# Loading the second expert's weights after attention instead of during it

**Trace summary.** One profiled execution on the slowest core, in us unless ns is written; L12 is line 12 of the kernel. 1 busy time (PEld: TensorE's weight loads), 2 busy tenths in 40 slices (PEclk: granted clock), 3 DMA queues, 4 the chain that ended last, 5 costly groups with the idle time before them and its releaser, 6 DMA issues.

```text
span 1172.9 us, 19457 instructions
## 1 busy us (share of the span) xinstructions
PE 1120.0 (95%) x6316; PEld 979.7 (84%) x6317; DVE 410.6 (35%) x699; ACT 290.5 (25%) x651; POOL 484.5 (41%) x334
## 2 busy tenths in 40 slices
PE   7999259999999999999999998999999999999998
PEld 6899248888888888888888878999999999999997
DVE  5688542222222222222222234432332422423222
ACT  5788201211211211111111113221121211211211
POOL 6776054188957657483968229510010100100000
PEclk9899669999999999999999999999999999999999
DMA  8898358567533434242534223220020010200000
GB/s 273 261 287 280 101 165 261 172 211 244 180 116 92 132 96 126 86 134 65 157 100 137 89 72 99 73 81 1 1 81 0 19 61 0 80 0 0 27 1 27
DMA packets 61869, 128.74 MB, mean 110 GB/s; under 512 B 12272, under 2 KB 20464, under 8 KB 61840
## 3 DMA queue, kind: packets, MB, share of 16 engines
q0 software_dynamic: 18128, 64.42, 18.4%
q1 hardware_dynamic: 31472, 41.65, 10.7%
q10 hardware_dynamic: 12240, 22.29, 5.8%
HBM read 94.21 MB, written 34.11 MB: 109 GB/s over the span
## 4 chain that ended last, share of the span: by engine, by line
PE 93%; DVE 2%; DMA 2%; ACT 1%; POOL 1%; issue 1%; SPq 0%; ACTq 0%; DVEq 0%; POOLq 0%
PE bank L491 14%; PE bank L493 14%; PE bank L492 14%; PE bank L598 4%; PE bank L600 4%; PE bank L599 4%; PE wide L600 4%; PE wide L598 4%; PE wide L599 4%; PE wide L545 3%; PE wide L616 3%; PE wide L453 3%; PE wide L618 3%; PE wide L617 3%; PE bank L420 2%; PE bank L508 2%
## 5 line engine op out<-in xcount | busy, mean ns | idle before, releaser
L1018 POOL TENSOR_TENSOR wts<-stage,cfs 128x1024 fp32r<-128x1024 f32 x82 | 156.3, 1906 | 140.3 <-PE bank L493 130.0
L1020 POOL TENSOR_TENSOR wts<-stage,wts 128x1024 fp32r<-128x1024 f32 x82 | 196.7, 2399 | 6.4
L787 DVE TENSOR_TENSOR hid<-wide,hid 128x512 fp32r<-128x512 f32 x86 | 59.5, 692 | 266.2 <-ACT hid L919 266.2
L491 PE MATMUL bank<-wts,xin 128*128 x344 | 140.3, 408 | 2.9 <-DVE xin L781 2.9
L491 PE MATMUL bank<-wts,hid 128*128 x344 | 139.5, 406 | 0.4 <-issue 0.4
L919 ACT CAST hid<-wide 128x512 fp32r<-128x512 f32 x86 | 50.5, 587 | 348.0 <-PE wide L545 324.0
L1104 POOL DMA_INDIRECT rest<-ysort,posi x36 | 34.4, 955 | 247.5 <-PE bank L581 237.8
L493 PE MATMUL bank<-wts,xin 128*128 x344 | 136.6, 397 | 0.0
L492 PE MATMUL bank<-wts,xin 128*128 x344 | 136.5, 397 | 0.0
L493 PE MATMUL bank<-wts,hid 128*128 x344 | 135.9, 395 | 0.0
L492 PE MATMUL bank<-wts,hid 128*128 x344 | 135.8, 395 | 0.0
(11 more groups left out here) (122 smaller groups left out, 1884.3 us busy)
## 6 DMA issues: line engine op xcount, KB each, us to landing
stage<-wexp POOLq DMA_DIRECT2D x64, 512.0 KB, 4.1
xsort<-rest SPq DMA_DIRECT2D x43, 256.0 KB, 3.2
ysort<-rest ACTq DMA_DIRECT2D x43, 256.0 KB, 2.1
rest<-xsort ACTq DMA_DIRECT2D x42, 256.0 KB, 2.9
stage<-wffn POOLq DMA_DIRECT2D x18, 512.0 KB, 3.9
arena<-vt SPq DMA_DIRECT2D x24, 260.0 KB, 4.3
arena<-kt SPq DMA_DIRECT2D x24, 256.0 KB, 3.4
arena<-qt SPq DMA_DIRECT2D x24, 192.0 KB, 4.6
```

What stands on the lines that cost most here:

```text
L491: pe.matmul(dst, lhs[:, 0, c, :], w_hi_at, start=first, stop=False)
L787: nc.vector.tensor_tensor(hT[:, 1, cs, :], wide[0][:, half, :].rearrange("p (c i) -> p c i", c=4), hT[:, 0, cs, :].bitcast(F32), ALU.subtr ...
L1018: nc.gpsimd.tensor_tensor(hi, stage[u][:], cvec(K_ONE, 1).to_broadcast([P, CH]), ALU.mult).then_inc(w_hi, 1)
L1020: nc.gpsimd.tensor_tensor(lo, stage[u][:], hi.bitcast(F32), ALU.subtract).then_inc(w_lo, 1)
```

**Timings so far.**

- median of 3 runs: 1172.07 us (1171.41 to 1173.06)
- profiled execution: time, span: 1174.69 us, 1172.9 us
- TensorE, VectorE, ScalarE, GpSimd busy: 95%, 35%, 25%, 41%
- the chain that ended last: TensorE 93%
- mean granted TensorE clock: 0.981 of full speed
- 10 to 30 us: share of DMA engines busy, rate: 0.88, 283 GB/s
- 30 to 50 us: the same, and the granted clock: 0.84, 268 GB/s, clock 0.83
- 90 to 110 us: the same: 0.94, 297 GB/s, clock 1.00
- first use of the last scores by VectorE: 117.52 us
- load of the last logits (on the chain): 129.06 us, 2.65 us long
- first gather; first expert matmul: 155.16 us; 161.53 us
- TensorE busy from 200 to 280 us: 80.0 of 80 us

**Task.**

```python
# attention: per head a mask of 32 positions, plain or with dilation 4
attn = softmax(where(mask, q @ k.T / sqrt(64), -1e9)); x = attn @ v      # -> (2304, 512)
# experts
noisy = x @ w_gate + log1p(exp(x @ w_noise)) * noise
top2 = the two largest of noisy; w = softmax of these two
for e in range(8):
    out[tokens of e] += w * (relu(x[tokens of e] @ w1[e]) @ w2[e])       # 512 -> 1024 -> 512
# feed-forward
return (silu(x @ w_gate2) * (x @ w_val)) @ w_out                         # 512 -> 1536 -> 512
```

**Modification.** The wait in `load` lets pieces 2 to 7 (expert 0) through at later steps of attention, and pieces 8 to 15 (expert 1) only when all 24 steps' scores are done. On GpSimd, expert 1's first four pieces now come ahead of the tile numbers and the first 7 gathers; behind each of the other four pieces follow 5 gathers.

```diff
                 if isinstance(n, int) and n < 2 * PER:
-                    pool.wait_ge(scores, 2 * min(3 * n // 2 - 2, TILES))
+                    pool.wait_ge(scores, 2 * (3 * n - 4 if n < PER else TILES))
...
             expert_weights(0, 0)
-            expert_weights(1, 1)
-            (tile numbers, wait for r_index, as in tile_tokens below)
...
-            for t in range(AHEAD):
-                gather(t)
+            def tile_tokens():
+                pool.wait_ge(r_const, 64)
+                pool.wait_ge(r_tile_onehot, 1)
+                for c in range(4):
+                    part = slice(9 * c, 9 * c + 9)
+                    S = [P, 9, MT]
+                    nc.gpsimd.tensor_tensor(aval[:, part, :], aval[:, part, :],
+                                            rvec(R_TOK, 2 * TT)[:, part].unsqueeze(2).to_broadcast(S),
+                                            ALU.mult).then_inc(r_tile_token, 1)
+                pool.wait_ge(r_index, 1)
+
+            FIRST = 7
+
+            def routed_then_gathers(c):
+                if c == 3:
+                    tile_tokens()
+                    for t in range(FIRST):
+                        gather(t)
+                if c > 3:
+                    for t in range(FIRST + 5 * (c - 4), FIRST + 5 * (c - 3)):
+                        gather(t)
+
+            expert_weights(0, 0)
+            expert_weights(1, 1, between=routed_then_gathers)
             slot_free(2)
             expert_weights(2, 0, between=gather_some)
```

More of the change, by code:

```diff
@@ L1042, in _ @@
             pool.wait_ge(const_in, 32)
-            expert_weights(0, 0)
-            expert_weights(1, 1)
[L1047 to L1056, removed]
             def gather(t):
@@ L1073, in gather_some @@
                     gather(t)
-            for t in range(AHEAD):
-                gather(t)
+            def tile_tokens():
[17 more added lines that the diff above has]
+                        gather(t)
+            assert FIRST + 5 * 4 == AHEAD
+            expert_weights(0, 0)
+            expert_weights(1, 1, between=routed_then_gathers)
             slot_free(2)
```

**Outcome.** Run time went up by 0.54%.

The changed kernel takes 1179.03 us (median of 7 runs, 1176.84 to 1182.64) beside 1173.06 us of the kernel before in the same session (7 runs, 1171.41 to 1174.11): ratio 1.0054, 95% interval 1.0035 to 1.0072. It is 6.0 us slower. The prediction was 1168.5 us with a range to 1176.

What follows compares the result with a forecast made beforehand. The prediction took attention to be paced by TensorE, with one large hole from a backlog of bytes. Terms of -5.5 us in attention and +2 us behind it summed to -3.5 us: 1168.5 us, range 1162 to 1176.

Steps and rivals of the forecast that it cites:

- ready in time for the tile numbers: Behind the last scores: five GpSimd conversions make 26 us, ready at about 144 us, against tile numbers multiplied at 146.5 us.
- The terms for the stretch: Between last scores and gathers: 1.5 us for loads meeting the logits' load plus 0.5 us for GpSimd late, +2 us.
- loads that meet the logits' load: Behind the last scores: moved loads meet the logits' load (2.65 us, on the chain) and the zero store, +1.5 us.
- a late GpSimd: Behind the last scores: GpSimd coming late now and then, +0.5 us.
- The term for attention: In attention: 4 us of stall go and 1.5 us of low clock with them, -5.5 us.
- the hole: Attention, 25.77 to 42.68 us: a store holds up its buffer, read as a backlog of bytes; 4 us of stall go.
- the low clock: Attention, step behind the hole: 5.9 us at a lowered clock; 1.5 us of low clock go with the stall.
- TensorE's pace in attention: Later attention steps: TensorE's own pace, 4.45 us for an undisturbed step, gains nothing from the transfers taken out.
- Behind the gathers: After the gathers: conversions end well before 240 us, when expert 1's weights are wanted; TensorE is full there.
- The strongest way to slower: Loads drag behind the zero store, GpSimd reaches tile numbers 6 us late, hole stays: 1178 us; slower overall 0.23.

**Why the prediction was wrong.**

**The cause of the loss.** The change moves GpSimd's conversions of weights into the stretch in which VectorE sorts the tokens (about 20 us), nearly alone on the chain of waits, with TensorE idle. VectorE's operations on two SBUF inputs wait there until the running conversion is over: 0.3 to 0.4 us become 1.9 to 2.5 us. The way from the last scores to the first gather grew from 37.6 to 44.3 us. With expert 1's conversions, and most of their loads with them, put behind the sorting, it was 37.7 us and the kernel took 1171.75 us, the same as before (ratio 1.0002, 0.9981 to 1.0022). With the loads kept and the conversions replaced by fills that only write, it was 38.3 us and 1172.72 us. With conversions alone, and no load, added to the kernel before, it was 45.0 us and 1179.56 us; the profiled execution of that kernel lost 3.6 us behind the first gather too, where TensorE's granted clock was lower, so there it is the way that measures the conflict. The Trainium skill, page "SBUF — State Buffer", section "Who interferes with whom", states this: a VectorE instruction with two SBUF inputs contends with a GpSimd instruction that reads SBUF, not with one that only writes it. This case's traces agree on both halves: 1.87 to 2.52 us beside conversions, 0.31 and 0.40 us beside fills.

**The step that failed: two engines counted as if they ran beside each other.** The prediction asked of the stretch behind attention whether GpSimd would be ready in time for the tile numbers. It was: ready at 143.7 us, where 144 us had been forecast. The prediction never asked what GpSimd's work does to VectorE's: the stretched operations are 6.05 of the 6.62 us by which the way grew. The profile before could hardly warn: the same conversions ran all through attention, and VectorE's long operations there took 0.68 or 0.69 us, beside conversions or not. Each of those has at most one input from SBUF (the scores and the outputs come from PSUM); the sorting has two. What was harmless in one stage was not in the next.

**The terms for the stretch, 2 us in sum.** 1.5 us were meant for loads that meet the logits' load: 0.5 to 0.9 us measured (3.16 to 3.34 us in the three traces with all of these loads, 2.44 to 2.68 us in the others). 0.5 us were meant for a late GpSimd: it was not late. The 6 us that VectorE waits for GpSimd had no term.

**The term for attention, -5.5 us.** It was read wrongly and then taken for lasting. The chain of waits listed score matmuls at 25.77 and 42.68 us, and I took that for two steps. They are three: the chain leaves out what does not lie on it, and TensorE's own timeline has two more groups, at 30.16 and 35.09 us:

```profile
30.16 1.12 PE L420 MATMUL bank<-arena 64*96 64x128 f32 x16
35.09 1.12 PE L420 MATMUL bank<-arena 64*96 64x128 f32 x16 [0.42 <-DMA arena<-qt]
```

Three steps took 16.9 us instead of 13.4, and the next 5.9 instead of 4.45. The loss by the hole and the low clock was 5.0 us, not 9.4, so the term was larger than all there was to remove. The trace of the changed kernel has no hole. But a second profile of the kernel before has none either, with the same loads, and with the early loads let through later that kernel took 0.9992 of its time (0.9980 to 1.0004). One trace showed an accident of one execution; what makes the hole in it was not found. The last scores are used at 117.5 and 114.7 us in the two traces before, at 115.4 and 110.8 us in the two after: the difference of the schedules is no larger than that of executions.

**What was right.** TensorE's pace in attention did not change by taking transfers away (4.4 us a step). Behind the gathers the pieces came in time: TensorE was busy for all of the 100 us from 180 to 280. The strongest way to slower named nearly the right time, 1178 us, but by luck, since its mechanism was another: a GpSimd that comes late behind the zero store.

**What stays open.** From the first gather to the end it is 1019.4 and 1018.7 us in the two traces of the changed kernel, against 1017.7 and 1017.8 us before. The runs with the pieces behind the sorting (1019.0 us) and with fills (1018.8 us) have it as well, so it is not from the conflict. Most of it goes with TensorE's granted clock. In the 5 us that start 10 us behind the first gather, with TensorE busy all the time, the clock is 0.99 and 1.00 of full speed (2.4 GHz) in the two traces before, and 0.76 and 0.84 in the two of the changed kernel, since it rises from 0.50 (1.2 GHz) later; it is 0.81 with the pieces behind the sorting and 0.85 with fills. The missing shares of 5 us are 0.75 to 1.2 us, an estimate, of the 0.9 to 1.7 us. Why the clock rises later with this schedule stays open.

**What to carry to other kernels.**

Before work of GpSimd is moved beside work of VectorE, look at the operands on both sides: two SBUF inputs on VectorE against a GpSimd operation that reads SBUF can cost the rest of a GpSimd operation each time, here about 2 us for an instruction of 0.3 us. Long GpSimd operations belong where VectorE reads at most one input from SBUF, or where it is off the critical path. A hole seen in one trace is worth a second trace before its removal is counted as a gain, and steps are counted on the engine's timeline, not on the chain.

**What the runs showed of the hardware that was not expected.**

- A VectorE operation that waits for GpSimd is recorded as a long one: its busy time grew (410.6 to 418.7 us in all) and no idle time stands before it. In a list of waits the conflict does not appear; in the durations it does.
- The wait is for one GpSimd operation, not for all that are queued: the stretched VectorE operations end 0.16 to 0.20 us behind it, beside the next one. Two of them, one L703 in each trace of the changed kernel, are recorded as starting 0.4 us ahead of the conversion that they end behind, while GpSimd issues a load, and take 2.50 and 2.52 us. What holds them in those 0.4 us was not found.
- In all kernels here the one-hot rows (L756) and the tile numbers run at the same time on the two engines, and the four L756 do not take the same time. This is line L756 in the kernel before (duration ns min/median/max):

```profile
L756 DVE TENSOR_TENSOR arena<-tile_row,arena x4: 1350/1981/1986, 146.2 to 151.3; 128x1152 f16<-128x1152 f32 x4
```

  The shortest is 0.6 us shorter than the others. That may be the same conflict; no run took it away. It would cost VectorE 1.9 us, but little of that would come off the time: the chain of waits goes over GpSimd's tile numbers, which end at 154.0 us, and not over the L756, which end at 153.3 us.
